# Three PSUM banks for the up products, two for a pair of heads, and unit sums copied by ScalarE

## The edit

Up products rotate over three banks, so that an up product waits for the `g_lo` three slots before it and no longer two. A pair of heads has two banks: the first holds q, then the additions, then the outputs; the second holds k, then the scores. In unit 0 the pairs 1 and 3 use two banks of `acc_ps`, which is idle then. A pair's transposes wait until the sums of the pair that last used the same banks are copied. A pair's outputs no longer run with the next pair's products: they come one slot after its own products, behind that slot's down product, and ScalarE copies them at the end of the slot. In unit 0 the next pair's transposes and its level products on VectorE come one slot earlier. The copies of a unit's sums from `acc_ps` move from VectorE to ScalarE.

```diff
-        h_ps = ctx.enter_context(nc.psum_tensor("h_ps", [P, 2, 512], F32))
+        h_ps = ctx.enter_context(nc.psum_tensor("h_ps", [P, HBANKS, 512], F32))      # HBANKS = 3
-        at_ps = ctx.enter_context(nc.psum_tensor("at_ps", [P, 3, 512], F32))
-        q_ps, k_ps, y_ps = at_ps[:, 0, :], at_ps[:, 1, :], at_ps[:, 2, :]
-        add_ps, score_ps = q_ps, k_ps
+        at_ps = ctx.enter_context(nc.psum_tensor("at_ps", [P, 2, 512], F32))
+        def first_bank(n):
+            return acc_ps[:, 0, :] if n in (1, 3) else at_ps[:, 0, :]
+        def second_bank(n):
+            return acc_ps[:, 1, :] if n in (1, 3) else at_ps[:, 1, :]
...
         (TensorE)
             def to_dims(n):
                 pe.wait_ge(s_tm, 64 * (n + 1))
-                if n:
-                    pe.wait_ge(s_st, CHUNKS * n)
-                    pe.wait_ge(s_keep, 2 * n)
+                same = n - 2 if n < PAIRS else n - 1
+                if same >= 0:
+                    pe.wait_ge(s_y, 2 * (same + 1))
+                    pe.wait_ge(s_keep, 2 * (same + 1))
+                if n % PAIRS == 0:
+                    pe.wait_ge(s_DT, n // PAIRS + 1)
...
-            def products(n, k):
+            def products(n):
                 additions(n)
                 pe.wait_ge(s_kT, n + 1)
-                pe.wait_ge(s_kd, n + 1)
-                if k:
-                    inter_ready(n - 1)
                 for c in range(CHUNKS):
                     near_scores(n, c)
-                    if k:
-                        inter(n - 1, c)
+                pe.wait_ge(s_kd, n + 1)
                 for c in range(CHUNKS):
                     last = far_scores(n, c)
                 last.then_inc(s_score, 1)
-                if k:
-                    intra(n - 1)
+            def outputs(n):
+                inter_ready(n)
+                for c in range(CHUNKS):
+                    inter(n, c)
+                intra(n)
+            def opening(s):
+                if s == 0:
+                    to_dims(0)
+                if s < 12 and s % 3 == 1:
+                    products(s // 3)
+                if s < 12 and s % 3 == 2:
+                    if s // 3 + 1 < PAIRS:
+                        to_dims(s // 3 + 1)
+                    outputs(s // 3)
...
-                if s >= 2:
-                    pe.wait_ge(s_glo, s - 1)
+                if s >= HBANKS:
+                    pe.wait_ge(s_glo, s - HBANKS + 1)
...
                 if u >= 0:
                     down(u * FS + s)
+                if 0 <= u < UNITS - 1 and s < 12 and s % 3 == 2:
+                    outputs(PAIRS * (u + 1) + s // 3)
...
         (ScalarE)
-                    if s < 12 and s % 3 == 0:
+                    if s < 12 and s % 3 == 0 and (a or s == 0):
                         dims(n)
-                    if s in (4, 7, 10, 12):
-                        values(n - 1)
-                    if s in (7, 10, 12):
-                        x_high(a, (n - 1) % PAIRS - 1)
+                    if a == 0 and s < 9 and s % 3 == 2:
+                        dims(n + 1)
+                    if s in (6, 9, 12):
+                        x_high(a, s // 3 - 2)
...
+            def finish(u):
...
+                for c in range(KM):
+                    if c < KM - 1:
+                        act.wait_ge(s_acc, u * (KM - 1) + c + 1)
+                    else:
+                        act.wait_ge(s_g_free, (u + 1) * FS)
...
+                    copy(dst, acc_ps[:, c, 0:U]).then_inc(s_acc_free, 1)
...
                     g_high(u * FS + s + LAG)
+                if unit_ok(u + 1) and s < 12 and s % 3 == 2:
+                    values(PAIRS * (u + 1) + s // 3)
...
+                if u >= 0 and s == FS - 1:
+                    finish(u)
...
         (VectorE)
-                if unit_ok(a) and s < 12 and s % 3 == 0:
+                if unit_ok(a) and s < 12 and s % 3 == 0 and (a or s == 0):
                     levels(n)
+                if a == 0 and s < 9 and s % 3 == 2:
+                    levels(n + 1)
...
-                if u >= 0 and s == FS - 1:
-                    finish(u)
...
         (GpSimd)
-                if unit_ok(a) and s in (8, 11, 13):
-                    input_chunk(a, {8: 0, 11: 1, 13: 2}[s])
+                if unit_ok(a) and s in (7, 10, 13):
+                    input_chunk(a, s // 3 - 2)
```

More of the change, by code:

```diff
@@ L28 @@
 LAG = 2
+HBANKS = 3
 WRING = 6
@@ L376, in to_dims @@
                 pe.wait_ge(s_tm, 64 * (n + 1))
-                if n:
-                    pe.wait_ge(s_st, CHUNKS * n)
-                    pe.wait_ge(s_keep, 2 * n)
-                for t, dst in ((0, q_ps), (1, k_ps)):
+                same = n - 2 if n < PAIRS else n - 1
[4 more added lines that the diff above has]
+                    pe.wait_ge(s_DT, n // PAIRS + 1)
+                for t, dst in ((0, first_bank(n)), (1, second_bank(n))):
                     for i in range(TILES):
@@ L389, in block_decays @@
                     pe.wait_ge(s_y, 2 * PAIRS * b)
-                nc.tensor.transpose(y_ps[:, 0:P], dpad[:, :, :].rearrange("p h d -> p (h d)"), ident[:, :]).then_inc(s_DTp, 1)
+                nc.tensor.transpose(first_bank(PAIRS * b)[:, 0:P], dpad[:, :, :].rearrange("p h d -> p (h d)"), ident[:, :]).then_inc(s_DTp, 1)
             def additions(n):
@@ L399, in additions @@
                     for (d0, d1), (t0, t1) in zip(DROWS, TROWS):
-                        last = nc.tensor.matmul(add_ps[d0:d1, c * D:(c + 1) * D], kS[t0:t1, c, :], vv[t0:t1, n % 2, c, :],
+                        last = nc.tensor.matmul(first_bank(n)[d0:d1, c * D:(c + 1) * D], kS[t0:t1, c, :], vv[t0:t1, n % 2, c, :],
                                                 start=True, stop=True, skip_group_check=True)
@@ L406, in near_scores @@
                 for (d0, d1), (t0, t1) in zip(DROWS, TROWS):
-                    nc.tensor.matmul(score_ps[t0:t0 + 36, c * 48:c * 48 + 24], kT[d0:d1, c * 48:c * 48 + 36],
+                    nc.tensor.matmul(second_bank(n)[t0:t0 + 36, c * 48:c * 48 + 24], kT[d0:d1, c * 48:c * 48 + 36],
                                      odd[d0:d1, c], start=True, stop=True, skip_group_check=True)
@@ L411, in far_scores @@
                 for (d0, d1), (t0, t1) in zip(DROWS, TROWS):
-                    last = nc.tensor.matmul(score_ps[t0:t0 + 36, c * 48 + 24:c * 48 + 48], kd[d0:d1, c * 24:c * 24 + 36],
+                    last = nc.tensor.matmul(second_bank(n)[t0:t0 + 36, c * 48 + 24:c * 48 + 48], kd[d0:d1, c * 24:c * 24 + 36],
                                             q24[d0:d1, c, :], start=True, stop=True, skip_group_check=True)
@@ L418, in inter_ready @@
                 pe.wait_ge(s_st, CHUNKS * (n + 1))
[L419 to L422, removed]
             def inter(n, c):
@@ L430, in inter @@
                     st = St[d0:d1, c, :] if c else carry[d0:d1, k, :]
-                    last = nc.tensor.matmul(y_ps[d0:d1, c * CHUNK:(c + 1) * CHUNK], st,
+                    last = nc.tensor.matmul(first_bank(n)[d0:d1, c * CHUNK:(c + 1) * CHUNK], st,
                                             q48[d0:d1, c * CHUNK:(c + 1) * CHUNK], start=c == first, stop=False,
@@ L441, in intra @@
                     for (d0, d1), (t0, t1) in zip(DROWS, TROWS):
-                        last = nc.tensor.matmul(y_ps[d0:d1, c * CHUNK:(c + 1) * CHUNK], vv[t0:t1, n % 2, c, :],
+                        last = nc.tensor.matmul(first_bank(n)[d0:d1, c * CHUNK:(c + 1) * CHUNK], vv[t0:t1, n % 2, c, :],
                                                 pT[t0:t1, n % 2, c, :], start=False, stop=True, skip_group_check=True)
                 last.then_inc(s_yp, 1)
-            def products(n, k):
+            def products(n):
                 additions(n)
                 pe.wait_ge(s_kT, n + 1)
-                pe.wait_ge(s_kd, n + 1)
-                if k:
-                    inter_ready(n - 1)
                 for c in range(CHUNKS):
                     near_scores(n, c)
-                    if k:
-                        inter(n - 1, c)
+                pe.wait_ge(s_kd, n + 1)
                 for c in range(CHUNKS):
@@ L465, in attention @@
                 n = PAIRS * a + s // 3
-                if unit_ok(a) and s < 12:
+                if unit_ok(a) and a and s < 12:
                     if s % 3 == 0:
@@ L469, in attention @@
                     if s % 3 == 1:
[L470 to L476, removed]
+                        products(n)
+                if a == 0:
+                    opening(s)
                 if unit_ok(b) and s == 13:
@@ L499, in up @@
                         pe.wait_ge(s_x, u * KM + c + 1)
-                    last = three(h_ps[:, s % 2, 0:U], wi_hi[:, f, c * P:(c + 1) * P], wi_lo[:, f, c * P:(c + 1) * P],
+                    last = three(h_ps[:, s % HBANKS, 0:U], wi_hi[:, f, c * P:(c + 1) * P], wi_lo[:, f, c * P:(c + 1) * P],
                                  x_hi[:, u % 2, c, :], x_lo[:, u % 2, c, :], c == 0, c == KM - 1)
@@ L574, in dims @@
                     act.wait_ge(s_q48, n)
```

(61 more changed lines are left out.)

## The computation

```python
for t in range(S):
    state = alpha[:, :, t, :, None] * state + np.einsum('bhd,bhe->bhde', k[:, :, t], v[:, :, t])
    y[:, :, t] = np.einsum('bhd,bhde->bhe', q[:, :, t], state)

def _moe_ref(x, w_in, w_out):
    h = x @ w_in
    g = np.where(h >= 1, h, np.where(h <= -1, 0.0, (h + 1) ** 2 / 4))
    return g @ w_out

def _moe2_ref(x, w_in, w_out):
    h = x @ w_in
    g = h * np.clip(h + 3.0, 0.0, 6.0) / 6.0
    return g @ w_out
```

## Baseline

| what | value |
|---|---|
| time, median of 3 (lowest to highest) | 1076.21 us (1074.81 to 1076.48) |
| time of the profiled execution | 1073.86 us, span 1072.1 us |
| PE (TensorE) busy | 950.6 us, 89% |
| DVE (VectorE) busy | 608.0 us, 57% |
| ACT (ScalarE) busy | 419.0 us, 39% |
| POOL (GpSimd) busy | 247.0 us, 23% |
| join, DVE, into `h_ps` | 256 times, 560 ns each |
| `g_hi`, ACT, from `h_ps` | 256 times, 490 ns each |
| `g_lo`, DVE, from `h_ps` | 558 ns (second layer), 551 ns (first) |

### Profiler output for the unedited kernel

How to read it: one execution, slowest core, us unless ns; L and a number is a source line. 1 busy time by engine, 2 the same in 40 slices (tenths; PEclk the granted TensorE clock), 3 DMA queues, 4 the chain that set the end, 5 groups by cost and what they waited for, 6 DMA issues and landing times.

```text
span 1072.1 us, 24088 instructions
## 1 busy us (share of the span) xinstructions
PE 950.6 (89%) x9864; PEld 926.6 (86%) x9864; DVE 608.0 (57%) x1223; ACT 419.0 (39%) x801; POOL 247.0 (23%) x296
## 2 busy tenths in 40 slices
PE   0025788999999999999999999999999999999998
PEld 0024687989989989899899999999999999999998
DVE  5638568687685895868855466533433343434343
ACT  1101434535444454454454554333333333333332
POOL 5233532242322432324220143210101010101000
PEclk9999899999999999999999999999999999999999
DMA  8573761824527338354252224000000000000000
GB/s 191 139 139 59 170 116 35 187 56 118 106 57 162 60 82 156 60 133 88 48 125 58 58 67 125 1 1 24 23 1 23 1 23 1 23 1 23 1 23 23
DMA packets 164910, 74.62 MB, mean 70 GB/s; under 512 B 132864, under 2 KB 150976, under 8 KB 164800
## 3 DMA queue, kind: packets, MB, share of 16 engines
q1 hardware_dynamic: 154576, 57.15, 23.9%
q10 hardware_dynamic: 10224, 15.93, 6.6%
HBM read 51.12 MB, written 20.74 MB: 67 GB/s over the span
## 4 chain that ended last, share of the span: by engine, by line
PE 57%; DVE 3%; issue 1%; ACT 1%; ACTq 0%; DVEq 0%
PE acc_ps L481 9%; PE h_ps L481 9%; PE h_ps L483 9%; PE acc_ps L483 9%; PE h_ps L482 9%; PE acc_ps L482 9%; PE at_ps L442 1%; DVE prod L682 1%; PE at_ps L400 1%; PE at_ps L431 1%; DVE sS L686 1%; PE at_ps L412 0%; ACT g L623 0%; PE at_ps L383 0%; ACT g L626 0%
## 5 line engine op out<-in xcount | busy, mean ns | idle before, releaser
L790 DVE SCALAR_TENSOR_TENSOR h_ps<-g,h_ps 128x384 f32<-128x384 f32 x256 | 143.5, 560 | 274.5 <-ACT g L628 169.1
L543 ACT ACTIVATE g_hi<-h_ps 128x384 fp32r<-128x384 f32 x256 | 125.5, 490 | 133.5 <-DVE h_ps L790 133.0
L481 PE MATMUL h_ps<-x_hi,wa_hi 128*128 128x384 f32 x384 | 132.2, 344 | 20.3 <-DVE g_lo L796 20.2
L628 ACT ACTIVATE g<-h_ps,half_bias 128x384 f32<-128x384 f32 x128 | 74.5, 582 | 179.6 <-PE h_ps L483 179.6
L481 PE MATMUL acc_ps<-g_hi,wb_hi 128*128 128x384 f32 x384 | 136.0, 354 | 1.0 <-DVE x_mid L819 1.0
L623 ACT ACTIVATE g<-h_ps,half_bias 128x384 f32<-128x384 f32 x128 | 74.3, 581 | 148.5 <-PE h_ps L483 135.4
L483 PE MATMUL h_ps<-x_hi,wa_lo 128*128 128x384 f32 x384 | 130.4, 340 | 0.0
L482 PE MATMUL h_ps<-x_lo,wa_hi 128*128 128x384 f32 x384 | 130.3, 339 | 0.0
L483 PE MATMUL acc_ps<-g_hi,wb_lo 128*128 128x384 f32 x384 | 129.5, 337 | 0.8 <-issue 0.8
L482 PE MATMUL acc_ps<-g_lo,wb_hi 128*128 128x384 f32 x384 | 129.1, 336 | 0.0
L481 PE MATMUL acc_ps<-wa_hi,g_hi 128*128 128x384 f32 x384 | 128.7, 335 | 0.0
(11 more groups left out here) (105 smaller groups left out, 1705.8 us busy)
## 6 DMA issues: line engine op xcount, KB each, us to landing
pT<-d_p SPq DMA_DIRECT2D x32, 168.0 KB, 2.8
x_mid<-in_q ACTq DMA_DIRECT2D x32, 144.0 KB, 4.5
d_q<-x_mid SPq DMA_DIRECT2D x16, 288.0 KB, 2.5
d_k<-x_mid SPq DMA_DIRECT2D x16, 288.0 KB, 3.6
d_e<-prod SPq DMA_DIRECT2D x16, 288.0 KB, 3.3
tm<-d_q SPq DMA_DIRECT2D x64, 72.0 KB, 2.6
tm<-d_k SPq DMA_DIRECT2D x64, 72.0 KB, 2.6
kS<-d_e SPq DMA_DIRECT2D x64, 72.0 KB, 3.1
```

Of the source, the lines that this page charges most:

```text
L481: nc.tensor.matmul(out_ap, hi_l, hi_r, start=start, stop=False, skip_group_check=True)
L543: return nc.scalar.activation(dst, src, ACT.Copy, **kw)
L628: nc.scalar.activation(g[:, s % 2, :], h_ps[:, s % 2, 0:U], ACT.Relu, bias=half_bias[:, 1:2], scale=1.0).then_inc(s_sq, 1)
L790: nc.vector.scalar_tensor_tensor(full, g[:, s % 2, :], ops[0], full, ops[1], ops[2]).then_inc(s_g, 1)
```

## Expected

TensorE was taken to bound the kernel from the first up product to the end. From 1076.2 us, -14 us for waits and +0.5 us for copies gave 1062.7, predicted as 1062 us, range 1054 to 1074.

## Timing with the edit

New time over old: 1.0029, so close to no change.

The changed kernel takes 1078.35 us (median of 16, 1076.12 to 1081.33), the kernel before 1074.6 us beside it (median of 16). The ratio is 1.0029, with a 95% interval of 1.0016 to 1.0041: slower by about 3 us. The profiled execution took 1080.19 us, with a span of 1078.2 us.

What follows compares the result with a forecast made beforehand.

Steps and rivals of the forecast that it cites:

- the up product's waits for `g_lo`: First layer, 110 to 580 us: 20.2 us of waits in 15 pieces shrink to 3 us kept.
- the third bank: Up products: with three banks instead of two alternating, the up product that waits for the low half is free to run.
- left TensorE's work as it was: Second layer: 1,154 matmuls in 200 us, 173 ns each, which nothing in the change shortens; no term for longer work.
- -14 us for waits: First layer: of 20.2 us of waits for the low half, 3 us stay and another 3 us are lost.
- +0.5 us for copies: Merged pair banks: a pair's sums must be copied before the next pair's transposes, counted as +0.5 us.
- the handover in the merged banks: Before the next pair's transposes: two copies take 0.99 us, under the up product's 1.56 us; +0.5 us counted.
- the unit sums that ScalarE copies: Copies of a unit's sums by ScalarE instead of VectorE: counted as nothing.
- the time before the first up product: Start of the kernel: VectorE's stream sets the pace and its work stays the same, 0 us.
- part of the first unit's gain as lost to loads: Longest wait, 4.3 us, while DMA engines are 94% busy: the next wait's load may land no earlier, 3 us lost.
- The danger that it named: 28 overlapped pairs: outputs one slot earlier, VectorE's states and kept scores 0.8 us late, 22 us back, 1084 us; slower 0.14.

## Afterwards

### Why the prediction was wrong

It forecast 1062 us (1054 to 1074) and faster at 0.77; measured are 1078.35 us against 1074.6, a ratio of 1.0029 (1.0016 to 1.0041).

**The main cause.** The change takes a pair's outputs away from the next pair's scores and gives them a slot of their own. A slot is an up and a down product, 3.12 us when nothing else is in it; a unit is 16 slots. Before, 16 slots with attention and next to no waits (the seventh unit) took 65.66 us; after, 69.66 us, with the same matmuls at the same granted clock. With the outputs only moved behind the scores, in the same slot and with the banks of before, the kernel took 1089.49 us against 1074.83 (ratio 1.0133, 1.0094 to 1.0171). With the whole new order but as many banks as before it took 1079.41 us against 1073.53 (ratio 1.0052, 1.0034 to 1.0069), and its 16 slots 69.66 us, as in the changed kernel.

A pair loses 1.31 us. Its outputs are two sets of matmuls: inter, of the states, and intra, of the kept scores, which adds to the sums of inter. 0.48 us are lost because inter no longer runs beside the near scores, the first of the two sets of scores; 0.51 because intra follows right behind inter, with no far scores between them; and 0.32 because the outputs are a block of their own between up and down products. The split into 0.48 and 0.51 comes from one run, which had all near scores, then inter, the far scores and intra in one slot: that slot took 6.42 us, against 5.94 with inter written in turn with the near scores and 6.93 with inter right ahead of intra. In the slots of a unit the 1.31 us are 3.7 us (one of its three slots with both had been 0.24 us longer), 0.1 us more in each of three slots with transposes makes it 4.0, and seven units make 28 us, an estimate that takes every unit as the seventh.

Why inter cost little there: the near scores read partitions 0 to 47 and 64 to 111 and write the other half, inter writes the half that it reads. In the timeline before the change the two start in turn, 0.02 us apart, and the slot with both, far scores and intra takes 5.94 us, only 0.72 us more than the products alone at 5.22 us. The Trainium skill, "TensorEngine Tiling (Array Packing)", section "Tile-to-Partition Mapping", has four 64x64 tiles, one for each pair of input half and output half, and under "Key Properties" it says: "Different tiles can execute LdWeights and Matmul in parallel". By that rule near scores and inter, if they run in such tiles, fill all four. The trace agrees: the two start in turn, and written apart they cost 0.48 us more; the tiling mode itself is not in it.

**Step by step.**

- The forecast let the up product's waits for `g_lo`, the low half that VectorE writes, nearly vanish. They did: from 110 to 580 us they were 20.2 us, and the changed kernel has none.
- It gave the third bank as the reason. Wrong for the time: with two banks and all else as in the change the kernel took 1079.36 us (ratio 1.0037, 1.0021 to 1.0053), no different from three banks. There the waits for `g_lo` were 9.3 us of the 20.2 (from 200 to 620 us 3.1 of 10.6). The new order took the larger part; the third bank took the 9.3 us, and waits for copies and loads came in their place. That the waits went, as forecast, was in this part luck. Before, VectorE's longest row work, four rows, fell into a slot in which TensorE had an up product, transposes and a down product, 3.81 us of work, and TensorE waited for the `g_lo` behind the rows. The kernel before, VectorE and then TensorE:

```profile
442.34 0.56 DVE L790 SCALAR_TENSOR_TENSOR h_ps<-g,h_ps 128x384 f32<-128x384 f32 x1 [1.58 <-ACT g L626]
...
447.62 0.55 DVE L796 TENSOR_TENSOR g_lo<-h_ps,g_hi 128x384 fp32r<-128x384 f32 x1
...
442.53 0.33 PE L481 MATMUL h_ps<-x_hi,wa_hi 128*128 128x384 f32 x1
...
446.17 0.34 PE L483 MATMUL acc_ps<-g_hi,wb_lo 128*128 128x384 f32 x1
448.23 0.44 PE L481 MATMUL h_ps<-x_hi,wa_hi 128*128 128x384 f32 x1 [1.72 <-DVE g_lo L796]
```

In the changed kernel VectorE is as slow over the same rows (join at 445.25, `g_lo` at 450.54 us), but TensorE has the outputs to do first, from 445.54 us on, and the up product that waited before starts at 451.40 us without a wait:

```profile
445.25 0.56 DVE L834 SCALAR_TENSOR_TENSOR h_ps<-g,h_ps 128x384 f32<-128x384 f32 x1 [1.18 <-ACT g L642]
...
450.54 0.55 DVE L840 TENSOR_TENSOR g_lo<-h_ps,g_hi 128x384 fp32r<-128x384 f32 x1
...
445.54 0.29 PE L439 MATMUL at_ps<-q,carry 48*48 48x48 f32 x4
...
446.62 0.92 PE L450 MATMUL at_ps<-pT,vv 48*48 48x48 f32 x32 [0.16 <-PE at_ps L439]
...
451.40 0.33 PE L495 MATMUL h_ps<-x_hi,wa_hi 128*128 128x384 f32 x1
```

That the third bank isn't needed for it is seen in the kernel with two banks, in which a slot of this kind took 3.95 us, against 5.70 us before the change.

- Its sum took the waits that go and left TensorE's work as it was: this is the step that failed. The sum had a term of -14 us for waits and one of +0.5 us for copies, and none for the price of the same matmuls in another order. Over the second to the sixth unit waits gave back 15.2 us (20.1 to 4.9) and the work took 20.0 us; in the seventh, which had nothing to give back, it took 4.0 us more. From the first up product to the second layer the profiled executions are 6.9 us apart: about 28 us more work and about 21 us less of waiting. So the waits gave back more than the 14 us forecast, and the missing term was larger still.
- It gave 0.5 us to the handover in the merged banks, where the next pair's transposes wait for the copies. Nothing can be seen of it. The slots in which these transposes run last 3.92 us in the changed kernel, and 3.92 to 3.95 us where the outputs have a bank of their own and the transposes wait for no copy of them.
- It counted nothing for the unit sums that ScalarE copies. They help a little. With the copies given back to VectorE the changed kernel took 1081.86 us (ratio 1.0062, 1.0045 to 1.0079), and the first down product of a unit waited 6.0 us for them in five units, not 3.4.
- It left the time before the first up product as it was, and took part of the first unit's gain as lost to loads: about right. The first up product came at 115.7 us after 115.5, and the 4.3 us of the first wait for `g_lo` were met by 3.7 us more waiting for loads (8.2 after 4.5 us).
- The danger that it named, states and kept scores that come late, at 1084 us, is not in the changed kernel, where from 200 to 620 us no output matmul waits for VectorE; that the time came close to this side has another cause. The danger is real one slot earlier: with the inter matmuls written beside the near scores of their own pair, waits for the states cost 27.5 us in that stretch, TensorE's granted clock fell to 0.50 for 23.8 us behind them, and the kernel took 1100.54 us.

What stays open: why the five full units still lose 4.9 us in the changed kernel is read from the trace alone (the loads that ScalarE issues ahead of the copies), and no run tested it. The first unit's 16 slots took from 79.4 to 87.4 us in the traces of the eight kernels, with landing times of loads in it, so a difference there of 3 us between two traces can't be put down to the change. The clock has a part in that spread: from 115 to 200 us it was granted at 0.92 both before and after the change (at 0.50 for 13.6 us), and at 0.96 in the two kernels with the new order and two banks for the up products (at 0.50 for 6.8 us).

### What to carry to other kernels

A forecast that sums waits must also price the work that is written in another order: find a stretch in which nothing waits, before and after, and compare its length. Here small matmuls that write the half of the partitions that they read cost least in turn with those that write the other half, and more by themselves or right ahead of what adds to them. A wait for a helper engine can go away through a further buffer or through work for the waiting engine just where the helper is slow; undo each part alone before crediting the buffer, and look whether another wait has come in its place.

### What the hardware showed that was not expected

- 32 inter matmuls of 48x48 took 0.93 us by themselves and cost 0.48 us less in all when written in turn with 32 near scores.
- Intra, which adds to the sums of inter, cost 0.51 us more a pair right behind inter than with 32 independent matmuls (the far scores) between the two, where the profile shows 0.16 us as idle.
- The same outputs cost 0.32 us more as a block of their own between full-size products than behind the scores. The Trainium skill, "TensorEngine Tiling (Array Packing)", "Key Properties", says that a change of the tiling mode drains the engine; the trace agrees in that one block more costs time, though it shows neither the mode nor the drain.
- The busy time of TensorE grew by 22 us for the same 9,864 matmuls at the same granted clock, so the busy time measures the order too and not the work alone.
- Waits of 1.4 to 2.1 us on TensorE cost more than their length: in the kernel with inter beside the near scores of its own pair the granted clock fell from 1.00 to 0.50 six times within 2 us after one, for 23.8 us in all, about 12 us of time (an estimate).
